# Reciprocals of the softmax sums spread through DRAM instead of through GpSimd, TensorE and ScalarE, and the first block's mixes made whole on GpSimd

## The edit

The reciprocals of a cell (128 queries x 4) are stored to a small DRAM array, four of them in turn, one number to a packet, and loaded back twice with a broadcast over 64 partitions each, one for each head of the pair. SyncE issues the store and the two loads of cell c - 3 behind the loads of cell c. VectorE adds the 1e-9 itself, and makes the reciprocals ahead of the next cell's maximum. The spreading on GpSimd, TensorE and ScalarE is gone. GpSimd no longer goes cell by cell: it makes all of the first block's eight mixes (two products and their sum, then the low part) and the low parts of the first weights in one row; ScalarE makes the high parts at other turns than before.

```diff
+        rows = [nc.dram_tensor(f"rows{i}", (4, P), F32).ap() for i in range(4)]
...
-        MIX_AT, LOW_OF = (5, 6, 10, 11, 15, 16, 20, 21), {8: 0, 9: 1, 13: 2, 14: 3, 18: 4, 19: 5}
-        WEIGHTS_AFTER, WEIGHTS_AT, LOW_AT = (6, 14, 18), (7, 17, 22), (12, 23)
+        HIGH_AT = (8, 10, 12, 14, 17, 19, 21, 23)
+        WEIGHTS_AFTER = (6, 14, 18)
...
+        def scale_out(sp, c):
+            sp.wait_ge(recip_done, c + 1)
+            if c >= 4:
+                sp.wait_ge(d_scale[c % 4], 32 * (c // 4))
+            sp.dma_start(rows[c % 4].rearrange("n q -> q n"), den[:, c % 2, :], allow_slow_non_contiguous=True).then_inc(d_rows[c % 4], 16)
+
+        def scale_in(sp, c):
+            sp.wait_ge(d_rows[c % 4], 16 * (c // 4 + 1))
+            if c >= 4:
+                sp.wait_ge(xT_done, c - 3)
+            for u in range(2):
+                row = rows[c % 4].rearrange("(j u) q -> u j q", u=2)[u]
+                sp.dma_start(scale_x[c % 4][u * D:(u + 1) * D, :].rearrange("d (j q) -> d j q", j=2), row.partition_broadcast(D)).then_inc(d_scale[c % 4], 16)
...
-            for c in range(CELLS):
-                load_cell(sp, c)
+            for c in range(CELLS + 3):
+                if c < CELLS:
+                    load_cell(sp, c)
+                if 0 <= c - 3 < CELLS:
+                    scale_out(sp, c - 3)
+                    scale_in(sp, c - 3)
...
-            po.tensor_scalar(x_f[n % 2][:, :, :], xT[:, n % C, :, 0:HB], one[:, n % C:n % C + 1], None, ALU.mult).then_inc(mix_a, 1)
+            po.tensor_scalar(f[:, :, :], xT[:, c, :, 0:HB], one[:, c:c + 1], None, ALU.mult).then_inc(mix_a, 1)
+            if n:
+                po.wait_ge(mix_f, n)
+            po.tensor_scalar(now[:, :, :], xT[:, c, :, 1:HB + 1], mu[:, c:c + 1], None, ALU.mult).then_inc(mix_b, 1)
+            po.wait_ge(mix_a, n + 1)
+            po.wait_ge(mix_b, n + 1)
+            po.tensor_tensor(f[:, :, :], f[:, :, :], now[:, :, :], ALU.add).then_inc(mix_f, 1)
...
+            for n in range(2 * C):
+                pool_mix(po, n)
+                if n == C:
+                    pool_weights_hi(po, 0)
+                    pool_weights(po, 0)
+                if n:
+                    pool_mix_lo(po, n - 1)
...
-                if 0 <= i - 2 < CELLS:
-                    pe_spread(pe, i - 2)
...
-                if 0 <= i - 3 < CELLS:
-                    act_scale(ac, i - 3)
...
         def dve_recip(ve, c):
+            ve.wait_ge(probs_done, 4 * c + 4)
+            if c >= 2:
+                ve.wait_ge(d_rows[(c - 2) % 4], 16 * ((c - 2) // 4 + 1))
+            d = den[:, c % 2, :]
+            ve.tensor_scalar(d, total[:, c % 2, :], 1e-9, None, ALU.add).then_inc(den_done, 1)
             ve.wait_ge(den_done, c + 1)
-            d = den[:, c % 2, :]
             ve.reciprocal(d, d).then_inc(recip_done, 1)
...
-            ve.wait_ge(scale_done, c + 1)
-            ve.tensor_tensor(xT[:, hp, b, 1 + blk * HB:1 + (blk + 1) * HB], x_view(c), scale_x[:, :], ALU.mult).then_inc(xT_done, 1)
+            ve.wait_ge(d_scale[c % 4], 32 * (c // 4 + 1))
+            ve.tensor_tensor(xT[:, hp, b, 1 + blk * HB:1 + (blk + 1) * HB], x_view(c), scale_x[c % 4][:, :], ALU.mult).then_inc(xT_done, 1)
...
             for i in range(STEPS + 1):
+                if 0 <= i - 1 < CELLS:
+                    dve_recip(ve, i - 1)
                 if i < CELLS:
                     dve_maximum(ve, i)
-                if 0 <= i - 1 < CELLS:
-                    dve_recip(ve, i - 1)
```

More of the change, by code:

```diff
@@ L74, in windowed_attention_mlp @@
         ntop, total = ab("ntop", [P, 2, 4]), ab("total", [P, 2, 4])
-        den, recip, scale_x = ab("den", [P, 2, 4]), [ab(f"recip{i}", [P, 4, D]) for i in range(2)], ab("scale_x", [P, HB])
+        den, scale_x = ab("den", [P, 2, 4]), [ab(f"scale_x{i}", [P, HB]) for i in range(4)]
+        now = ab("now", [P, B, HB])
         rel = ab("rel", [P, W])
@@ L123, in windowed_attention_mlp @@
         s_full, pv_done = ([sem(f"{n}{u}") for u in range(2)] for n in ("s_full", "pv_done"))
-        top, probs_done, pT_full, pT_act, pT_dve, den_done, recip_done, spread, spread_full, scale_done, xT_done = (
-            sem(n) for n in ("top", "probs_done", "pT_full", "pT_act", "pT_dve", "den_done", "recip_done", "spread", "spread_full", "scale_done", "xT_done"))
+        top, probs_done, pT_full, pT_act, pT_dve, den_done, recip_done, xT_done = (
+            sem(n) for n in ("top", "probs_done", "pT_full", "pT_act", "pT_dve", "den_done", "recip_done", "xT_done"))
+        d_rows, d_scale = ([sem(f"{n}{slot}") for slot in range(4)] for n in ("d_rows", "d_scale"))
         chain = sem("chain")
@@ L128, in windowed_attention_mlp @@
         w_hi, w_lo, unit = sem("w_hi"), sem("w_lo"), sem("unit")
-        mix_a, mix_f, x_hi, x_lo = (sem(n) for n in ("mix_a", "mix_f", "x_hi", "x_lo"))
+        mix_a, mix_b, mix_f, x_hi, x_lo = (sem(n) for n in ("mix_a", "mix_b", "mix_f", "x_hi", "x_lo"))
         g_full = sem("g_full")
@@ L165, in x_view @@
             return bank[:, O_BANK[c % 2], 0:HB]
-        def spread_view(c):
-            return bank[:, O_BANK[c % 2], HB:2 * HB]
         TABLES = [("first", 0), ("first", 1), ("odd", 1), ("first", 2), ("odd", 2), ("first", 3), ("odd", 3),
@@ L433, in pool_one_less @@
                 po.tensor_scalar(one[:, :], mu[:, :], -1.0, 1.0, ALU.mult, ALU.add).then_inc(om_done, 1)
[L435 to L445, removed]
         def pool_mix(po, n):
-            one = omk if n < C else omr
+            c, f = n % C, x_f[n % 2]
+            one, mu = (omk, muk) if n < C else (omr, mur)
             po.wait_ge(om_done, 2)
-            po.wait_ge(xT_done, x_ready(0, n % C))
+            po.wait_ge(xT_done, x_ready(0, c))
             if n >= 2:
                 po.wait_ge(x_lo, n - 1)
-            po.tensor_scalar(x_f[n % 2][:, :, :], xT[:, n % C, :, 0:HB], one[:, n % C:n % C + 1], None, ALU.mult).then_inc(mix_a, 1)
+            po.tensor_scalar(f[:, :, :], xT[:, c, :, 0:HB], one[:, c:c + 1], None, ALU.mult).then_inc(mix_a, 1)
[5 more added lines that the diff above has]
+            po.tensor_tensor(f[:, :, :], f[:, :, :], now[:, :, :], ALU.add).then_inc(mix_f, 1)
         def pool_mix_lo(po, n):
@@ L478, in gpsimd @@
             po.wait_ge(pool_const, POOL_ALL)
[L479 to L500, removed]
+            pool_even(po)
+            pool_numbers(po)
+            pool_tests(po)
+            pool_one_less(po)
+            for n in range(2 * C):
[5 more added lines that the diff above has]
+                    pool_mix_lo(po, n - 1)
+            pool_weights_hi(po, 1)
+            pool_weights(po, 1)
+            pool_mix_lo(po, 2 * C - 1)
+            pool_weights_hi(po, 2)
             branch(po, load_flag(po), general_pool)
@@ L529, in pe_prob_transposes @@
                 ins.then_inc(pT_full, 1)
[L531 to L537, removed]
         def pe_weighted(pe, c):
@@ L710, in act_pT @@
             ac.activation(pT[2 * (c % 2)][:, :, :, :], pT_view(0), ACT.Copy).then_inc(pT_act, 1)
[L712 to L716, removed]
         def act_weights(ac, u):
@@ L806, in scalar @@
                     chosen = load_flag(ac)
-                if i - 2 in MIX_AT:
-                    act_mix_hi(ac, 0, MIX_AT.index(i - 2), 1)
+                if i in HIGH_AT:
+                    act_mix_hi(ac, 0, HIGH_AT.index(i), 1)
             branch(ac, chosen, general_scalar)
@@ L1001, in vector @@
                     dve_pT(ve, i - 1)
[L1002 to L1005, removed]
                 if i + 1 < len(TABLES):
```

## The computation

```python
keep = is_global | is_local                  # 8 global keys, a window of 96
scores = np.where(keep, scale * (q @ k.T) + bias, -1e9)
a = np.exp(scores - scores.max(-1))
a = a / (a.sum(-1) + 1e-9)                   # the sums whose reciprocals are spread
x = a @ v                                    # then heads side by side: (B, S, 512)
x_prev = shift(x, 1)                         # by one position, zeros first
xk = mu_k * x + (1 - mu_k) * x_prev          # the mixes
xr = mu_r * x + (1 - mu_r) * x_prev
k = relu(xk @ w_k); v = k * k @ w_v; r = sigmoid(xr @ w_r)
x = r * v
out = x + relu(layernorm(x) * g_ln @ w_ch1) @ w_ch2
```

## Where the time went without the edit

| | before |
|---|---|
| time, median of 3 runs | 539.01 us (538.98 to 539.11) |
| profiled execution, its time / its span | 539.06 us / 537.0 us |
| TensorE busy | 528.2 us, 98% |
| VectorE busy | 219.8 us, 41% |
| ScalarE busy | 254.9 us, 47% |
| GpSimd busy | 235.1 us, 44% |
| granted TensorE clock | 1.0 |

### Profiler output for the unedited kernel

One profiled execution on the slowest core, in us unless ns is written; L12 is line 12 of the kernel. 1 busy time (PEld: TensorE's weight loads), 2 busy tenths in 40 slices (PEclk: granted clock), 3 DMA queues, 4 the chain that ended last, 5 costly groups with the idle time before them and its releaser, 6 DMA issues.

```text
span 537.0 us, 7679 instructions
## 1 busy us (share of the span) xinstructions
PE 528.2 (98%) x2776; PEld 427.2 (80%) x2776; DVE 219.8 (41%) x530; ACT 254.9 (47%) x509; POOL 235.1 (44%) x169
## 2 busy tenths in 40 slices
PE   6999999999999999999999999999999999999997
PEld 5878787888878888888888788888888888888885
DVE  6898884524883142200158841322334013221002
ACT  6789884655775344312147764454223114433110
POOL 3467665335334434435344335334443435335341
PEclk9999999999999999999999999999999999999999
DMA  5756651232322223232343232233342234232202
GB/s 176 195 155 193 197 168 42 79 118 78 100 91 85 79 85 112 79 114 81 88 147 119 82 115 79 79 101 96 81 115 78 79 117 156 80 113 84 83 36 78
DMA packets 51736, 56.85 MB, mean 106 GB/s; under 512 B 4081, under 2 KB 40945, under 8 KB 51697
## 3 DMA queue, kind: packets, MB, share of 16 engines
q1 hardware_dynamic: 49824, 53.20, 32.3%
q10 hardware_dynamic: 1872, 3.15, 1.6%
HBM read 53.19 MB, written 3.15 MB: 105 GB/s over the span
## 4 chain that ended last, share of the span: by engine, by line
PE 95%; DVE 1%; ACT 1%; issue 1%; DVEq 0%
PE bank L593 14%; PE bank L649 8%; PE bank L580 8%; PE bank L582 8%; PE bank L648 8%; PE bank L652 8%; PE bank L585 6%; PE bank L587 6%; PE bank L548 4%; PE bank L528 4%; PE bank L610 4%; PE bank L613 4%; PE bank L609 4%; PE bank L513 4%; PE bank L631 1%; PE bank L536 1%
## 5 line engine op out<-in xcount | busy, mean ns | idle before, releaser
L467 POOL TENSOR_TENSOR wlo<-raw,whi 128x1024 fp32r<-128x1024 f32 x78 | 188.4, 2416 | 253.8 <-PE bank L593 144.6
L723 ACT ACTIVATE whi<-raw 128x1024 fp32r<-128x1024 f32 x75 | 79.2, 1056 | 90.3 <-PE bank L652 90.3
L920 DVE SCALAR_TENSOR_TENSOR up_lo<-bank,up_hi 128x512 fp32r<-128x512 f32 x48 | 33.2, 692 | 109.3 <-ACT up_hi L769 109.3
L580 PE MATMUL bank<-z_hi,whi 128*128 128x512 f32 x192 | 75.9, 395 | 0.0
L649 PE MATMUL bank<-whi,up_lo 128*128 128x512 f32 x192 | 75.7, 394 | 0.0
L648 PE MATMUL bank<-whi,up_hi 128*128 128x512 f32 x192 | 75.6, 394 | 0.0
L582 PE MATMUL bank<-z_lo,whi 128*128 128x512 f32 x192 | 75.6, 394 | 0.0
L652 PE MATMUL bank<-wlo,up_hi 128*128 128x512 f32 x192 | 75.5, 393 | 0.0
L769 ACT ACTIVATE up_hi<-bank 128x512 fp32r<-128x512 f32 x48 | 28.7, 597 | 75.1 <-PE bank L593 75.1
L585 PE MATMUL bank<-up_lo,whi 128*128 128x512 f32 x144 | 57.2, 397 | 0.9 <-DVE x_f L929 0.9
L587 PE MATMUL bank<-up_lo,whi 128*128 128x512 f32 x144 | 56.7, 394 | 0.0
(11 more groups left out here) (104 smaller groups left out, 759.0 us busy)
## 6 DMA issues: line engine op xcount, KB each, us to landing
raw<-in_moe_w_ch SPq DMA_DIRECT2D x48, 512.0 KB, 3.5
qk_cell<-in_qk_cells SPq DMA_DIRECT2D x24, 308.0 KB, 3.9
raw<-in_moe_w_k SPq DMA_DIRECT2D x12, 512.0 KB, 3.5
raw<-in_moe_w_v SPq DMA_DIRECT2D x12, 512.0 KB, 3.8
v_cell<-in_v_cells SPq DMA_DIRECT2D x24, 192.0 KB, 2.4
raw<-in_moe_w_r SPq DMA_DIRECT2D x6, 512.0 KB, 3.5
out<-x_tok ACTq DMA_DIRECT2D x12, 256.0 KB, 2.4
counts_i<-in_n_local ACTq DMA_DIRECT2D x1, 1.0 KB, 2.4
```

The lines of the kernel that those rows point to most:

```text
L467: po.tensor_tensor(wlo[u % 2][:, :], raw[u % NW][:, :], whi[u % NW].bitcast(F32), ALU.subtract).then_inc(w_lo, 1)
L580: pe.matmul(o, hi[:, a], z_hi[:, c, :], start=c == 0, stop=False, skip_group_check=True)
L723: ac.activation(whi[u % NW], raw[u % NW][:, :], ACT.Copy).then_inc(w_hi, 1)
```

## Forecast, written ahead of the run

SyncE's pass, with the store's whole latency in it, was to replace TensorE as the pace: 5.2 us against 3.3 us for about 20 cells, 38 us, taken as 36 us, giving 575 us, range 550 to 591.

## Timing with the edit

Slower: a run takes 41.6% more time than it did.

The changed kernel takes 764.5 us (median of 4 runs, 758.2 to 767.0) against 539.06 us: 1.416 times as long, with a 95% interval of 1.408 to 1.424. The forecast was slower, 575 us, with 591 us as its upper end. The direction and the place were right, the size was not.

A forecast was written before the change was run, and what follows sets the result against it.

The forecast's parts named there:

- SyncE's pass: SyncE's queue in the attention stage: loads, store, wait for landing, two loads back; 5.2 us a pass against 3.3 us a cell.
- the store's own time: Store of the reciprocals, queued behind a cell's loads in SyncE's pass: estimated 0.2 us for its own packets.
- lower bound: Store not waiting behind the loads, landing like muk's load after 2.2 us: 3.7 us a pass, 8 to 10 us lost.
- the 20 cells: Attention stage: about 20 cells run at SyncE's pace, 20 x 1.9 = 38 us, taken as 36 us.
- TensorE's rest: After the last scores, which would start near 116 us instead of 80.17 us, TensorE's long rest follows unchanged.
- The spread taken off TensorE: Spreading of the reciprocals between transposes and scores, removed from TensorE: 24 x 0.21 = 5 us.

## Afterwards

### Why the prediction was right in direction and wrong in size

**What held.** The forecast said that the store and the two loads, put in SyncE's program order, would turn SyncE's pass into the pace of the cells, in TensorE's place. The trace of the changed kernel shows that: its chain through the cells is store landing (10.2 us), two issues back (1.24 us), two issues of loads, next store, with no TensorE in it. With the store and the waits for it taken out and the rest of the change left, the kernel took 539.8 us, the time of before within 0.2%. So the store's round trip is the whole loss. GpSimd's whole mixes, the other half of the change, were in that kernel too; what they cost, if anything, is less than the 5 us that stayed away (below).

**The step that failed: the store's own time.** The forecast's pass of SyncE was 5.2 us: 4.3 us until the loads have landed, 0.2 us for the store's own packets behind them, 0.7 us to issue the two loads back. The mis-sized term is the store. The 0.2 us rest on no row of the kernel before; in its lower bound the forecast priced the store like the load of muk (512 numbers of 4 bytes, 2.2 us). From its issue to its landing it took 10.2 us (median). The main cause of the measured outcome is this: the 512 reciprocals are written as 512 packets of 4 bytes that lie side by side in DRAM, and such a store lands only about 8 us after its packets are through (7.8 us for the first), while SyncE stands and waits. Written as four whole rows of 512 bytes, in the same place and with the same waits, the store landed after about 2.5 us and the kernel took 578.7 us: 186 of the 225 us gone. Written as 512 packets again but 512 bytes apart, it landed after 3.3 us, and the kernel took 591.1 us; as 128 neighbouring packets of 16 bytes it landed after 3.0 us, and the kernel took 590.6 us. So the packets have to be side by side, and as small or as many as here (which of the two was not tried); why the landing is then late stays open. The direction mattered as well as the size: a scattered read of the same shape is no row to price a scattered write by.

That the kernel with the store in whole rows came within 4 us of the forecast of 575 us is luck in part. Its pass of 5.4 us is made of other terms than the forecast's 5.2 us: the store landed about 3.7 us after the issue of the cell's first load, not 4.5; the two issues back took 1.24 us, not 0.7; and its chain lay on the store for only 26% of the time, on late loads of queries and keys (qk) for 29% and on TensorE for 23%.

The sum nearly closes: a pass of 13.1 us where 5.2 us were forecast is 7.9 us more; the 20 cells that the forecast counted at this pace make 158 us, and 575 + 158 = 733 us. The end of the stage (below) adds 25 us, which makes 758 us; 764.5 us were measured, and the last 6 us stay open.

What the memory does in the 8 us before the landing is in no trace here. The Trainium skill, page "DMA: Bandwidth & Descriptors", section "Specifications", says that transfers under 512 bytes lead to read-modify-write. The size alone did not set the time in these runs: packets of 4 bytes that lie 512 bytes apart landed after 3.3 us, neighbouring ones after 10.2 us; no run shows a read-modify-write itself.

**A term left out: the end of the stage.** The forecast had TensorE's rest follow unchanged. The last two cells' round trips fell on VectorE before it could empty the first mixer banks: TensorE stood 15.7 us for one bank, and 25.5 us were added between the first mixer product and the third weight unit's. This, too, comes from the slow store: with the store in whole rows the first mixer product started 40 us later than before and the kernel ended 39 us later, so nothing was added behind it. The rows of before couldn't show the wait, but the order of VectorE's program could.

**A gain that did not come.** The spread taken off TensorE was priced at 24 x 0.21 = 5 us. Without any store the kernel gained nothing (ratio 1.001); with the reciprocals put back behind the next cell's maxima as well it gained 0.24% (0.04 to 0.45%), 0.2 to 2.4 us. Ahead of the maxima they make VectorE wait for all four exponentials of a cell before the next cell's maxima, and the chain of that kernel went through VectorE, ScalarE and TensorE in turn; behind them it stayed on TensorE for long stretches at 3.1 us a cell. For the rest the trace shows cell loads that came late behind the loads back and the weight loads, and no piece of GpSimd's mixes in the chain of the cells; that the late loads account for all of it was not tried by itself.

**TensorE's clock.** In the slow stage the granted clock was 0.60 to 0.63 on the average (20 to 290 us), at 0.50, the 1.2 GHz level, for much of it, with TensorE idle for 5 to 8 us before a cell's scores (four cells between 90 and 140 us); its groups of score matmuls took 1.9 us instead of 1.05 us. It did not set the pace of the cells: no TensorE piece stood in their chain.

### What to carry to other kernels

Price a store by a store of the same packets: a transposing write of 4-byte neighbours to DRAM cost 10 us here, the same 2 KB in whole rows 2.5 us, and a scattered read 2.4 us. Even the fastest store left the kernel 39 us slower than before, so its packets were not the only fault. A wait for a round trip in the program of the engine that also issues the loads makes the whole round trip the pace of the loop, so either put the wait in another queue or keep the trip shorter than the loop (neither was tried here as it stands). When a wait moves ahead in an in-order engine, draw the loop through the other engines again, and look at what the last turns of the loop hold up.

### What the runs showed of the hardware

- A DMA's engines can be idle while it is still in flight: the first store's 512 small packets were through 1.3 us after the issue, and the landing came 7.8 us later.
- Loads queued behind such a store suffer with it: 11.3 us to landing instead of about 4 us, at a DMA share of 0.95 with 62 GB/s. The data itself was held back: single packets of 2464 bytes were recorded with up to 7.7 us, against 1.5 us at most before. The Trainium skill, page "DMA: Bandwidth & Descriptors", section "Queues, rings and completion order", has a DMA's semaphore increment land only after every earlier write from that DMA engine. Whether that adds to the lateness, no run here shows.
- The busy share of the DMA engines is not their throughput: 0.95 went with 62 GB/s, 0.60 with 190 GB/s.
- A quarter of the packets (128 of 16 bytes, side by side) did as well as spreading all 512 by 512 bytes: landings of 3.0 and 3.3 us, 590.6 and 591.1 us.
